# Experts with stationary weights and 240 moving tokens, and a second feed-forward in expert order

**Trace summary.** How to read it: one execution, slowest core, us unless ns; L and a number is a source line. 1 busy time by engine, 2 the same in 40 slices (tenths; PEclk the granted TensorE clock), 3 DMA queues, 4 the chain that set the end, 5 groups by cost and what they waited for, 6 DMA issues and landing times.

```text
span 927.5 us, 12737 instructions
## 1 busy us (share of the span) xinstructions
PE 856.0 (92%) x4781; PEld 720.9 (78%) x4782; DVE 446.9 (48%) x695; ACT 272.3 (29%) x510; POOL 97.9 (11%) x105
## 2 busy tenths in 40 slices
PE   5799999999999994199999999779999999999997
PEld 4499999999999972177777778658888888888886
DVE  5747766776676427156666555435213211131111
ACT  3123333333333434134344444222212111121111
POOL 6002211221121112400000000020001000000000
PEclk8569999999999997599999999969999999999999
DMA  4213323332322223666555655631001100010001
GB/s 129 52 47 89 82 76 82 104 90 75 82 67 57 92 99 140 243 219 209 188 201 198 202 203 186 214 91 45 1 1 42 51 0 1 1 47 1 0 1 46
DMA packets 51348, 86.99 MB, mean 94 GB/s; under 512 B 16504, under 2 KB 20824, under 8 KB 51296
## 3 DMA queue, kind: packets, MB, share of 16 engines
q1 hardware_dynamic: 49376, 79.99, 27.7%
q0 software_dynamic: 1920, 6.29, 2.1%
HBM read 60.53 MB, written 17.83 MB: 84 GB/s over the span
## 4 chain that ended last, share of the span: by engine, by line
PE 88%; DVE 5%; issue 4%; DMA 2%; ACT 0%; SPq 0%; POOL 0%; DVEq 0%; ACTq 0%
PE bank L1179 13%; PE bank L1390 7%; PE bank L1391 7%; PE bank L1392 7%; PE pair L1137 5%; PE bank L1330 3%; PE first_pair L1321 3%; PE first_pair L1322 3%; PE first_pair L1323 3%; PE bank L1331 3%; PE bank L1332 3%; PE first_pair L1163 3%; PE bank L1114 2%; PE first_pair L1165 2%; PE bank L1110 2%
## 5 line engine op out<-in xcount | busy, mean ns | idle before, releaser
L1179 PE MATMUL bank<-v_sb,prob 128*128 128x66 f32 x1152 | 143.1, 275 | 0.0
L1179 PEld LDWEIGHTS bank<-v_sb,prob 128*128 128x128 f32 x1152 | 142.5, 195 | 0.1
L809 DVE TENSOR_REDUCE neg_max<-pair 128x1 f32<-128x768 f32 x93 | 88.7, 954 | 65.8 <-PE pair L1137 65.7
L1068 DVE TENSOR_TENSOR g_sb<-bank,a_sb 128x512 f32<-128x512 f32 x36 | 24.9, 692 | 197.6 <-PE bank L1392 197.6
L1390 PE MATMUL bank<-x_hi,wt 128*128 128x512 f32 x288 | 115.3, 400 | 1.4 <-DVE x_lo L1037 1.4
L1391 PE MATMUL bank<-x_lo,wt 128*128 128x512 f32 x288 | 115.0, 399 | 0.0
L1392 PE MATMUL bank<-x_hi,wt 128*128 128x512 f32 x288 | 115.0, 399 | 0.0
L939 DVE TENSOR_TENSOR wt<-w_raw,wt 128x2048 fp32r<-128x2048 f32 x41 | 92.9, 2287 | 10.2 <-ACT wt L631 9.8
L562 ACT ACTIVATE prob<-first_pair 128x384 f32<-128x384 f32 x128 | 59.5, 490 | 128.4 <-PE first_pair L1165 128.0
L1390 PEld LDWEIGHTS bank<-x_hi,wt 128*128 128x128 f32 x288 | 54.9, 191 | 15.2 <-DVE x_lo L1037 1.8
L1392 PEld LDWEIGHTS bank<-x_hi,wt 128*128 128x128 f32 x288 | 54.8, 190 | 13.5
(11 more groups left out here) (199 smaller groups left out, 1403.6 us busy)
## 6 DMA issues: line engine op xcount, KB each, us to landing
w_raw<-in_moe_w_dram SPq DMA_DIRECT2D x32, 1024.0 KB, 5.4
x_slots<-zeros SPq DMA_DIRECT2D x10, 512.0 KB, 3.7
x_slot<-x_slots SPq DMA_DIRECT2D x18, 256.0 KB, 4.0
y_slots<-y_sb SPq DMA_DIRECT2D x16, 256.0 KB, 4.4
q_raw<-in_q_dram SPq DMA_DIRECT2D x16, 192.0 KB, 2.4
k_raw<-in_k_dram SPq DMA_DIRECT2D x16, 192.0 KB, 2.5
v_sb<-in_v_dram SPq DMA_DIRECT2D x16, 192.0 KB, 3.0
qb<-qa SPq DMA_DIRECT2D x16, 192.0 KB, 2.6
```

The source lines that it names most:

```text
L809: dve.tensor_reduce(neg_max[n % 2][:, t:t + 1], masked_in(n, t)[:, :, 0:HALF], AX.XY, ALU.max, negate=True).then_inc(mx_done, 1)
L1179: last = pe.matmul(o_tiles[:, t, :], prob[s][:, j, t * P:(t + 1) * P], v_in_sb[u][:, j, :], start=(j == 0 and t == 0), stop=(j == NT - 1), ...
```

**Starting point.**

| what | before |
| --- | --- |
| median of 3 runs | 931.95 us (930.84 to 942.74) |
| the profiled execution | 929.58 us |
| its span | 927.5 us |
| TensorE matmul busy | 856.0 us, 92% of the span |
| TensorE weight load busy | 720.9 us, 78% |
| VectorE, ScalarE, GpSimd busy | 446.9, 272.3, 97.9 us |
| granted clock of TensorE, mean | 0.947 |
| TensorE's share of the chain that ended last | 88% |
| DRAM read, written | 60.53 MB, 17.83 MB |

**Computes.**

```python
# attention: B, H, S, D = 2, 8, 768, 64; masked by cluster; its output is x (1536 x 512)
...
# experts: N, D, E, F = 1536, 512, 8, 1024
logits = xn @ en.T / tau
expert_idx = np.argmax(logits, axis=1)
...
gate_w = probs[np.arange(N), expert_idx]
for e in range(E):
    mask = expert_idx == e
    h = np.maximum(x[mask] @ w1[e], 0.0)
    out[mask] = gate_w[mask, None] * (h @ w2[e])
# second feed-forward: d_model 512, d_ff 1536
a = x @ w_a
b = x @ w_b
return (a * b @ w_out).astype(np.float32)
```

**Change tried.** The experts' stage now works in windows of up to 240 tokens of one expert. The 128 x 128 blocks of the weights are stationary, and the window's tokens, transposed and split, are moving. So h and y come out transposed: h goes through ReLU straight into its high part, and y is written to an array in SBUF, `y_all`, at the expert's own first token (windows may overlap; a later one overwrites the unused columns of the one before). The second feed-forward reads `y_all` in expert order, without a gather or a transpose. As a gate is one factor of a token's row and the second feed-forward is a product of two projections of it, the gate's square is multiplied into the rows of the output. Each token's output row and squared gate are scattered to DRAM in expert order and loaded back, and the output rows leave by an indirect DMA, issued by GpSimd. The raw weights are now loaded into the place where their low part will stand, ScalarE makes all the high parts, VectorE all the low parts, and the four chunks of an expert are requested once the first block of h of the expert before is full.

```diff
-SLOTS = TT + E - 1
+W = 240
+WB = W - P
+HB = FT // 2
+WINDOWS = (T + E * (W - 1)) // W
...
+                first, end = base_of(sp, e, WINDOWS - 1), base_of(sp, e + 1)
+                load_slots(first + 1)
+                sp.wait_ge(h_full, HB * first + 1)
+                for c in range(4):
+                    load_chunk(e + 1, c, 4 * (1 - par) + c)
+                rest_of_expert(sp, first, end, lambda g: load_slots(g + 1))
...
+            sp.wait_ge(y_full, 2 * base_of(sp, E))
+            for c in range(4):
+                load_chunk(E + 1, c, 4 + c)
+            load_chunk(E + 2, 0, 8)
...
-            pool.wait_ge(y_stored, 16 * base_of(pool, E) + 16)
...
             for j in range(TT):
-                if j >= 4:
-                    pool.wait_ge(x2_full, j - 3)
-                pool.indirect_dma_start(y_tok[j % 4][:], None, y_slots[:, :],
-                                        bass.IndirectOffsetOnAxis(ap=slot_of[:, j:j + 1], axis=0)
-                                        ).then_inc(y_back[j % 4], 16)
+                pool.indirect_dma_start(meta_rows[:, :], bass.IndirectOffsetOnAxis(ap=y_pos[:, j:j + 1], axis=0),
+                                        meta[:, j, :], None).then_inc(meta_out, 16)
+            pool.wait_ge(rows_ready, 1)
+            for j in range(TT):
+                if j % 2 == 0:
+                    pool.wait_ge(out_taken_act, j // 2 + 1)
+                else:
+                    pool.wait_ge(out_taken_dve, j // 2 + 1)
+                pool.indirect_dma_start(out[:, :], bass.IndirectOffsetOnAxis(ap=out_row[:, j:j + 1], axis=0),
+                                        out_sb[j % 2][:], None).then_inc(out_stored[j % 2], 16)
...
+            def relu(g, hb):
+                act.wait_ge(h_full, HB * g + hb + 1)
+                act.activation(ht_hi[:, 2 * hb:2 * hb + 2, :], bank[hb].rearrange("p (f t) -> p f t", f=2)[:, :, 0:W],
+                               ACT.Relu).then_inc(relu_done, 1)
+
+            def take_y(g, i, col):
+                act.wait_ge(y_full, 2 * g + i + 1)
+                act.activation(y_all[:, 2 * i:2 * i + 2, bass.ds(col, W)],
+                               pair[:, i, :].rearrange("p (f t) -> p f t", f=2)[:, :, 0:W], ACT.Copy).then_inc(y_taken, 1)
...
+            def x2_high(c, kk):
                 if c >= 1:
                     act.wait_ge(b_full, FFT * c)
-                act.activation(x2_hi[:, :, (j % 4) * P:(j % 4 + 1) * P],
-                               pair[:, j % 2, :].rearrange("p (k t) -> p k t", k=KD), ACT.Copy).then_inc(x2_hi_done, 1)
...
+                act.activation(x2_hi[:, kk, :], y_all[:, kk, 512 * c:512 * c + 512], ACT.Copy).then_inc(x2_hi_done, 1)
...
-                    pe.matmul(bank[half][:, :], xt_hi[:, kk, :], w[0], start=(kk == 0), stop=False)
-                    pe.matmul(bank[half][:, :], xt_hi[:, kk, :], w[1], start=False, stop=False)
-                    last = pe.matmul(bank[half][:, :], xt_lo[:, kk, :], w[0], start=False, stop=(kk == KD - 1))
...
+            def up(slots, hb, full):
+
+                for i in range(2):
+                    to = bank[hb][:, 256 * i:256 * i + W]
+                    for kk in range(KD):
+                        at = kk * (F // 2) + (2 * hb + i) % 4 * P
+                        w = [w_part(slots + hb // 2, part)[:, at:at + P] for part in range(2)]
+                        pe.matmul(to, w[0], xt_hi[:, kk, :], start=(kk == 0), stop=False)
+                        pe.matmul(to, w[0], xt_lo[:, kk, :], start=False, stop=False)
+                        last = pe.matmul(to, w[1], xt_hi[:, kk, :], start=False, stop=(kk == KD - 1))
+                last.then_inc(full, 1)
+
+            def down(slots, d):
+                to = pair[:, d // 2, 256 * (d % 2):256 * (d % 2) + W]
+                for ff in range(FT):
+                    at = ff * (DM // 2) + d % 2 * P
+                    w = [w_part(slots + 2 + d // 2, part)[:, at:at + P] for part in range(2)]
+                    pe.matmul(to, w[0], ht_hi[:, ff, :], start=(ff == 0), stop=False)
+                    pe.matmul(to, w[0], ht_lo[:, ff, :], start=False, stop=False)
+                    last = pe.matmul(to, w[1], ht_hi[:, ff, :], start=False, stop=(ff == FT - 1))
+                if d % 2:
+                    last.then_inc(y_full, 1)
...
-            for j in range(4):
-                turn_rows(j)
```

More of the change, by code:

```diff
@@ L109, in build, with weight_slot @@
+        out_sb = [sb(f"out_sb{i}", [P, DM], F32) for i in range(2)]
+        zeros = out_sb[0]
+        w_raw = []
+        def weight_slot(i, ctx=whole):
+            with ExitStack() as raw:
+                sb(f"w_high{i}", [P, WCH], F32, raw)
+                w_raw.append(sb(f"w_raw{i}", [P, WCH], F32, raw))
+            return sb(f"wt{i}", [P, 2, WCH], F32R, ctx)
+        wt = [weight_slot(0)]
         with ExitStack() as ctx:
             x_tok = sb("x_tok", [P, TT, DM], F32, ctx)
-            x_t = [sb("x_t0", [P, KD, S], F32, ctx)]
+        y_all = sb("y_all", [P, KD, T + W], F32)
@@ L112, in build @@
+        with ExitStack() as ctx:
+            x_t = [sb(f"x_t{i}", [P, KD, S], F32, ctx) for i in range(2)]
             lgt = [sb("lgt0", [E, S], F32, ctx)]
         with ExitStack() as ctx:
[L114 to L119, removed]
@@ L120, in build @@
-            y_sb = sb("y_sb", [P, DM], F32, ctx)
+            xt_hi = sb("xt_hi", [P, KD, W], F32R, ctx)
+            xt_lo = sb("xt_lo", [P, KD, W], F32R, ctx)
+            ht_hi = sb("ht_hi", [P, FT, W], F32R, ctx)
+            ht_lo = sb("ht_lo", [P, FT, W], F32R, ctx)
+            x_slot = [sb(f"x_slot{i}", [P, DM], F32, ctx) for i in range(2)]
         x2_hi = sb("x2_hi", [P, KD, 512], F32R)
         x2_lo = sb("x2_lo", [P, KD, 512], F32R)
-        y_tok = [sb(f"y_tok{i}", [P, DM], F32) for i in range(4)]
+        g_hi = [sb(f"g_hi{i}", [P, 512], F32R) for i in range(2)]
@@ L124, in build @@
+        g_lo = [sb(f"g_lo{i}", [P, 512], F32R) for i in range(2)]
         a_sb = sb("a_sb", [P, 512], F32)
         g_sb = sb("g_sb", [P, 512], F32)
[L126 to L133, removed]
@@ L136, in build @@
         weights = ExitStack()
-        wt = [sb(f"wt{i}", [P, 2, WCH], F32R, weights) for i in range(4)]
+        wt += [weight_slot(i, weights) for i in range(1, 8)]
         with ExitStack() as ctx:
-            x_t.append(sb("x_t1", [P, KD, S], F32, ctx))
             lgt.append(sb("lgt1", [E, S], F32, ctx))
@@ L151, in build @@
             base_r = sb("base_r", [P, E + 1], F32, ctx)
+            y_base = sb("y_base", [P, E + 1], F32, ctx)
             posm = sb("posm", [P, TT, E], F32, ctx)
             pos_f = sb("pos_f", [P, TT], F32, ctx)
[L154 to L157, removed]
+        wt.append(weight_slot(8, weights))
         weights.close()
@@ L250, in build @@
-        y_half, y_taken, y_stored = sem("y_half"), sem("y_taken"), sem("y_stored")
-        y_back = [sem(f"y_back{i}") for i in range(4)]
-        y_scaled, x2_full, x2_hi_done, x2_lo_done = sem("y_scaled"), sem("x2_full"), sem("x2_hi_done"), sem("x2_lo_done")
+        w_hi = [sem(f"w_hi{c}") for c in range(4)]
+        w_lo = [sem(f"w_lo{c}") for c in range(4)]
+        x_in = [sem("x_in0"), sem("x_in1")]
+        sx_full, sx_hi, sx_lo = sem("sx_full"), sem("sx_hi"), sem("sx_lo")
+        h_full, relu_done, ht_lo_done = sem("h_full"), sem("relu_done"), sem("ht_lo_done")
@@ L424, in load_slots @@
-                sp.dma_start(x_slot[:], src).then_inc(x_in, 16)
-            load_chunk(0, 0)
-            load_chunk(0, 1)
+                for i, rows in ((0, P), (1, WB)):
+                    sp.wait_ge(sx_full, 2 * g)
+                    at = g * W + i * P
+                    src = x_slots[at:at + rows, :] if isinstance(g, int) else x_slots[bass.ds(at, rows), :]
+                    sp.dma_start(x_slot[i][0:rows, :], src).then_inc(x_in[i], 16)
+            load_chunk(0, 0, 0)
             sp.wait_ge(x_done, HEADS)
@@ L429, in _ @@
             sp.wait_ge(t1_free, len(t1_index))
[L430 to L433, removed]
+            for c in (1, 2, 3):
+                load_chunk(0, c, c)
             sp.wait_ge(scattered, 16 * TT)
             load_slots(0)
[L436 to L447, removed]
@@ L454, in _ @@
             sp.wait_ge(slots_ready, 1)
             experts(sp, expert)
[L456 to L465, removed]
+            sp.wait_ge(meta_out, 16 * TT)
@@ L660, in tile @@
+            def tile(g, col, e=None, par=None):
                 relu(g, 0)
-                if split is not None:
-                    high_chunk(split[0], 3, 4 * split[1] + 3)
-                ht_high(g, 0)
+                if e is not None:
+                    high_chunk(e, 3, 4 * par + 3)
                 relu(g, 1)
+                relu(g, 2)
+                if e is not None:
+                    high_chunk(e + 1, 0, 4 * (1 - par))
+                relu(g, 3)
+                if e is not None:
+                    high_chunk(e + 1, 1, 4 * (1 - par) + 1)
@@ L665, in tile @@
```

(146 more changed lines are left out.)

260 lines of the change are left out of this document (83 added, 177 removed).

**Predicted.** The prediction took TensorE to bound both changed stages. From 932 us it took 19 for the experts, 12 for the gap and 4 for the second feed-forward net of the last rows' scatter: 897 us, range 880 to 926.

**Effect.** The kernel now needs 3.3% less time.

| what | before | after |
| --- | --- | --- |
| median | 933.11 us (4 runs, 930.84 to 942.74) | 905.54 us (4 runs, 901.12 to 926.72) |
| the profiled execution, its span | 929.58, 927.5 us | 909.49, 907.7 us |
| TensorE matmul busy, weight load busy | 856.0, 720.9 us | 824.3, 738.3 us |
| VectorE, ScalarE, GpSimd busy | 446.9, 272.3, 97.9 us | 417.0, 289.6, 106.1 us |
| DRAM read, written | 60.53, 17.83 MB | 57.11, 14.17 MB |

The change made the kernel faster: the ratio after to before is 0.967, with a 95% interval from 0.956 to 0.978. Of the four runs of the kernel after, the one of 926.72 us fell in a slower state of the chip (granted clock 0.934, against 0.968 to 0.975 in the others), which the ratio leaves out; the median of the other three is 901.59 us.

What follows compares the result with a forecast made beforehand.

Steps and rivals of the forecast that it cites:

- The gap: Between experts and second feed-forward: with y kept on chip, 15 us without products shrink to about 3, 12 us saved.
- The price of a 240-column product: Experts' products on TensorE: starts 0.115 us apart at 240 columns, with the weight load fitting in.
- the ways to a slower kernel: Experts: weight load not hidden, 54 us more, about 950 us; or a second window for one expert, 920; slower 0.10.
- The experts: Experts' stage, first to last product: 206 us before, 187 after, 19 us saved, through the transposes of h.
- 8 x 192 x 0.115 = 177 us, plus about 10 for 64 remaining transposes and the start: Experts' stage after: eight windows of 192 products at 0.115 us, plus about 10 us, make 187 us.
- The second feed-forward: Stage after the experts: loses 32 transposes and part of its slow-clock start, about 7 us saved.
- The tail: End of the kernel: scattering the last rows through GpSimd gives some 3 us back.

**Why the prediction was right, and where it wasn't.**

The forecast was 897 us (880 to 926) from 932; the medians are 905.54 and 933.11. So the direction and the range held. The sum behind the forecast came as near as it did in part by luck: it took 22 us too much off the experts and 8 too little off the second feed-forward, and these two errors offset each other in part. All its terms together took 35 us off; the medians lost 27.6 and the profiled executions 19.8.

- **The main cause of the gain is what stands behind the experts, not the experts: TensorE no longer waits for y to go through DRAM, and the second feed-forward's products follow each other more closely.** In the profiled executions the gap between the stages fell from 15.4 to 3.2 us and the second feed-forward, first to last product, from 309.8 to 295.0, while the experts went from 205.8 to 208.5.
- **The gap: right.** The forecast took 12 us off it because y no longer goes through DRAM and isn't turned; it lost 12.2. In the kernel before, TensorE stood idle there for 8.15 us at one stretch, waiting for the first gathered rows. When the second feed-forward of the kernel before was given rows gathered ahead of the results (the experts' inputs in place of y), the gap fell to 7.3 us, and the whole took 924.1 instead of 930.7 us: two thirds of the 12.2 us were the store and the gather; the rest, by subtraction, the turning.
- **The price of a 240-column product: right.** The forecast was 0.115 us from start to start, by the slope between 384 and 512 columns; it is 0.112. The weight load, 0.19 us as recorded, hid behind it, and eight windows sufficed. Neither of the ways to a slower kernel came true.
- **The experts: wrong, and the step that failed is "8 x 192 x 0.115 = 177 us, plus about 10 for 64 remaining transposes and the start".** It took TensorE as never waiting inside a window, as it hardly did before (1.3 us for the low part of h in the whole stage). The stage took 208.5 us: 172 of products, 6 of transposes, 20.5 of waits, and 10 in which products follow more slowly, 4 of them at low clock (44 products at 0.21 us) and 2 because a product ahead of a wait no longer overlaps the next. In the old order transposes and other products lay between making h and using it. In the new one the product with w2 comes right after the last block of h, and its first instruction waits for all of h: ReLU (0.57 us) and low part (0.66 us) of the last pair stand bare, 1.43 us in most windows, 12.9 in all. With a wait for each pair, that 12.9 became 1.6 and the stage 196.3 us. The other 7.6 us are waits between products with w1: 3.2 and 2.0 us at the first two transitions, 0.5 at a later one, 0.7 at the start of the last expert, 1.2 in the first window. The first two were waits for instructions behind a jump: a block of instructions was on its way in each of them. Without the code for second windows, which no expert needed here, the transitions lost their waits, and the stage took 199.2 us.
- **The second feed-forward: right in sign, mis-sized.** The term was 7 us for 32 transposes and the low clock; the stage lost 14.8, of which the closer starts are over half. The reason for the larger part is one that nothing in the change aims at: the buffers moved, so that tokens' parts and weights now start at the same place modulo 256 bytes, and a 512-column product takes 0.227 instead of 0.234 us. 160 unused bytes ahead of the weights in the kernel before, with nothing else changed, gave 9.4 of the 14.8 us, and 919.9 us in all where the kernel before took 933.2 beside it. The remaining 5 are what the transposes and the shorter stretch of low clock leave: 12 products of this stage were followed at the low clock's distance of 0.43 us or more before, 6 after.
- **The tail: right.** 3 us were set aside for the output rows' indirect DMA; from the last product to the end it takes 8.9 us instead of 5.0.

**What to carry to other kernels.**

When products become shorter, everything that was hidden by their length has to be looked at again: the vector work between two dependent products, and the fetching of code behind a jump. Interleave work that doesn't depend on the last block, or wait block by block. And when a change moves buffers, compare the distance between starts of an instruction that the change did not touch; if it moved too, addresses are a suspect, and a padding of a few bytes tests it.

**What was not expected of the hardware.**

- A TensorE product of fp32r operands, 128 x 128 by 512 columns, starts every 0.227 us where stationary and moving operand start at the same place modulo 256 bytes in SBUF, and every 0.232 to 0.234 us at distances of 32, 96 and 128 bytes. It was so in eight layouts, and for two groups of products in one trace. With 240 columns, moving seven of eight weight buffers by 64 bytes against the tokens' parts left the starts 0.112 us apart. The Trainium skill, "TensorE: Matmul & The Clock Gate", section "Step-by-step: what each phase is for", says that the array has two independent SBUF read ports, so that loading the next weights takes nothing from the running product. Here the place of one relative to the other costs about 3%, so the measurement decides: for these products the two reads aren't quite independent. What they share no run shows.
- TensorE waited 3.2 us, for nothing that the profile names as its releaser, at the first jump over code that isn't run, and 2.0 us at the first jump back to the start of a loop, each time with a block of 16 KB on its way on the instruction queue. The first wait alone cost more than the lower granted clock behind it (16 products at 0.21 instead of 0.11 us, 1.6 us).
